# Scores formed twice, the second time transposed, in the attention stage of a fused attention, mixture-of-experts and rational-layer kernel

**Profile.** How to read it: one execution, slowest core, us unless ns; L and a number is a source line. 1 busy time by engine, 2 the same in 40 slices (tenths; PEclk the granted TensorE clock), 3 DMA queues, 4 the chain that set the end, 5 groups by cost and what they waited for, 6 DMA issues and landing times.

```text
span 1166.6 us, 21183 instructions
## 1 busy us (share of the span) xinstructions
PE 1110.7 (95%) x6070; PEld 923.7 (79%) x6072; DVE 789.0 (68%) x1240; ACT 609.6 (52%) x1370; POOL 174.8 (15%) x201
## 2 busy tenths in 40 slices
PE   7999999935899999999999999999999999999998
PEld 4888888823788888888877788888888888888886
DVE  2578888887652521222224999988888898888986
ACT  2456666713342422222214766776776766766764
POOL 2033200036222311222122451000000000000000
PEclk8589999967899999999999999999999999999999
DMA  8367765442435111111124100200200200100000
GB/s 164 93 146 186 166 150 148 102 167 81 153 126 188 42 39 45 44 42 39 37 100 146 37 1 1 72 0 0 72 0 0 72 0 0 54 0 0 37 1 37
DMA packets 121709, 81.25 MB, mean 70 GB/s; under 512 B 99470, under 2 KB 100206, under 8 KB 121680
## 3 DMA queue, kind: packets, MB, share of 16 engines
q1 hardware_dynamic: 116416, 64.64, 19.7%
q0 software_dynamic: 5264, 16.26, 4.8%
HBM read 62.78 MB, written 19.40 MB: 70 GB/s over the span
## 4 chain that ended last, share of the span: by engine, by line
PE 90%; DVE 5%; SPq 2%; DMA 2%; issue 1%; ACT 0%; DVEq 0%; POOL 0%; POOLq 0%
PE ps L1551 7%; PE ps L1553 7%; PE ps L1552 7%; PE ps L1537 7%; PE ps L1539 7%; PE ps L1538 7%; PE ps L1308 6%; PE ps L1464 4%; PE ps L1466 4%; PE ps L1465 4%; PE ps L1443 4%; PE ps L1445 4%; PE ps L1444 4%; PE ps L1327 4%; PE ps L1347 2%; PE ps L1317 2%
## 5 line engine op out<-in xcount | busy, mean ns | idle before, releaser
L1551 PE MATMUL ps<-wout_hi,gT_hi 128*128 128x512 f32 x384 | 151.5, 394 | 2.1 <-DVE gT_lo L1214 2.1
L1553 PE MATMUL ps<-wout_hi,gT_lo 128*128 128x512 f32 x384 | 149.7, 390 | 0.0
L1552 PE MATMUL ps<-wout_lo,gT_hi 128*128 128x512 f32 x384 | 149.5, 389 | 0.0
L833 ACT ACTIVATE den<-ps 128x512 f32<-128x512 f32 x96 | 57.5, 598 | 159.0 <-PE ps L1539 159.0
L1537 PE MATMUL ps<-x2T_hi,win_hi 128*128 (+1 forms) x336 | 130.9, 390 | 0.9 <-DVE num L1193 0.9
L1539 PE MATMUL ps<-x2T_hi,win_lo 128*128 (+1 forms) x336 | 130.8, 389 | 0.0
L1538 PE MATMUL ps<-x2T_lo,win_hi 128*128 (+1 forms) x336 | 130.7, 389 | 0.0
L727 ACT ACTIVATE probs<-masked,negmax 96x128 f32<-96x128 f32 x256 | 99.1, 388 | 16.6 <-DVE negmax L916 16.6
L1087 DVE TENSOR_TENSOR xT_lo<-ps,xT_hi 128x512 fp32r<-128x512 f32 x27 | 18.6, 690 | 118.3 <-ACT xT_hi L771 118.3
L1187 DVE TENSOR_TENSOR num<-num,ps 128x512 f32<-128x512 f32 x96 | 65.8, 685 | 44.3 <-ACT num L834 44.2
L778 ACT ACTIVATE hT_hi<-ps 128x512 fp32r<-128x512 f32 x52 | 30.8, 597 | 116.3 <-PE ps L1453 66.1
(11 more groups left out here) (198 smaller groups left out, 2454.6 us busy)
## 6 DMA issues: line engine op xcount, KB each, us to landing
w_raw<-moe_w SPq DMA_DIRECT2D x32, 512.0 KB, 6.1
k_in<-k SPq DMA_DIRECT2D x32, 240.0 KB
v_in<-v SPq DMA_DIRECT2D x32, 240.0 KB
q_in<-q SPq DMA_DIRECT2D x32, 192.0 KB
x_rows<-x_sb SPq DMA_DIRECT2D x32, 192.0 KB, 3.0
out<-out_sb SPq DMA_DIRECT2D x24, 256.0 KB, 2.1
x_raw<-y_rows SPq DMA_DIRECT2D x22, 256.0 KB, 2.7
wout_raw<-moe_w_out SPq DMA_DIRECT2D x4, 1024.0 KB, 7.8
```

Of the source, the lines that this page charges most:

```text
L1551: mm(bank, gT_hi[:, gs, tok], wout_hi[:, f, :], start=f == 0, stop=False, skip_group_check=True)
L1552: mm(bank, gT_hi[:, gs, tok], wout_lo[:, f, :], start=False, stop=False, skip_group_check=True)
L1553: last = mm(bank, gT_lo[:, gs, tok], wout_hi[:, f, :], start=False, stop=f == FD - 1, skip_group_check=True)
```

**Old kernel.**

| | before |
|---|---|
| time, median of 3 runs | 1161.02 us (1155.84 to 1170.66) |
| profiled execution's own time | 1168.43 us |
| its span | 1166.6 us |
| TensorE busy | 1110.7 us (95%) |
| VectorE busy | 789.0 us (68%) |
| ScalarE busy | 609.6 us (52%) |
| mean granted TensorE clock | 0.962 |
| data moved by DMA | 81.25 MB in 121709 packets, 99470 of them under 512 B |

**Task.**

```python
# attention, in chunks of 32 queries: 4 batches, 8 heads, 768 positions, 64 wide
for c in range(nc):
    l_start, r_end = max(0, c_start - 16), min(S, c_end + 8)
    k_full = concat([mem_k, k[:, :, l_start:r_end]])      # 8 memory keys and a window
    v_full = concat([mem_v, v[:, :, l_start:r_end]])
    scores = scale * matmul(q_c, k_full.T)
    a = exp(scores - max(scores))
    out[:, :, c] = matmul(a / (sum(a) + 1e-9), v_full)
# mixture of experts: each of 3072 tokens (512 wide) goes to its one best of 8 experts
logits = x @ w_gate + modality_bias[modality_id]
# out[token] = gate * relu(x @ w1[e]) @ w2[e]
# rational layer: h = x @ w_in; P(h) / Q(h) @ w_out, 2048 wide inside
```

**Patch.**

- The host lays queries and keys out already transposed, with one contiguous row per partition and block, and values with a column of ones behind each head; four buffers of each are kept. The 120 keys of a block stay as they are.
- The mask and the shift by the maximum are added by products over 19 rows: rows 0 to 15 hold the negated maxima of 8 heads as two bf16 parts, rows 16 to 18 select the chunk.
- Scores are formed once as queries by keys, for the maxima alone, and once as keys by queries; the exponential is taken of the latter, four heads at a time, straight into the form that the product with the values takes. Sums of probabilities come from the column of ones.
- The gate's product has tokens in its output's rows, so that the logits need no transpose.
- The loops over the blocks are unrolled.

The diff, cut to its core (most of the removed lines stand in the kernel above):

```diff
-WARM_UP = 12
-FILL = (4, 4)
+WARM_UP = 16
+FILL = {-1: 6, 0: 6}
+QK_SLOTS, V_SLOTS, X_SLOTS = 4, 4, 4
+KINDS = 3
+AUG = 2 * HEADS + CPB
...
+def selectors():
+    sel = np.zeros((AUG, KINDS, HEADS, KEYS), np.float32)
+    for at in range(HEADS):
+        sel[at, :, at, :] = 1
+        sel[HEADS + at, :, at, :] = 1
+    for kind, j in enumerate((0, 1, BPS - 1)):
+        w = window_start(j)
+        for c in range(CPB):
+            first = j * QB + c * CHUNK
+            lo, hi = max(0, first - LEFT), min(SEQ, first + CHUNK + RIGHT)
+            sel[2 * HEADS + c, kind, :, NMEM:] = NEG
+            sel[2 * HEADS + c, kind, :, NMEM + lo - w:NMEM + hi - w] = 0
+    small = np.zeros((P, 2 * QB), np.float32)
+    for c in range(CPB):
+        small[2 * HEADS + c, c * CHUNK:(c + 1) * CHUNK] = 1
+    small[:QB, QB:] = np.eye(QB)
+    return bf16_bits(sel.reshape(AUG, -1)), bf16_bits(small)
...
+        load_qk(0)
+        sp.dma_start(small[:, :], small_bits.bitcast(BF16)).then_inc(small_in_a, 16)
+        sp.dma_start(sel[0:AUG, :, :, :].rearrange("p w h k -> p (w h k)"), sel_bits.bitcast(BF16)).then_inc(sel_in, 16)
+        load_qk(1)
+        load_v(0)
+        load_qk(2)
         sp.dma_start(ident[:, :], consts[:, 0:P]).then_inc(ident_in, 16)
...
         sp.dma_start(wg[:, :, :], w_gate.rearrange("(c p) e -> p c e", p=P)).then_inc(wg_in, 16)
...
+        load_v(1)
+        load_qk(3)
+        load_v(2)
+        for n in range(NB):
+            if n + QK_SLOTS < NB:
+                load_qk(n + QK_SLOTS)
+            store_x(n)
+            if n + V_SLOTS - 1 < NB:
+                load_v(n + V_SLOTS - 1)
...
+        def nmT_evac(n):
+            act.wait_ge(nmT_done, n + 1)
+            if n < 2:
+                act.wait_ge(aug_set, n + 1)
+            nc.scalar.activation(aug[0:2 * HEADS, n % 2, :], ps[0:2 * HEADS, PL, NMT], ACT.Copy).then_inc(nmT_out, 1)
+        def exps(n):
+            if n >= 2:
                 act.wait_ge(pv_done, n - 1)
...
+            for half in range(2):
+                act.wait_ge(st_done, 2 * n + half + 1)
+                nc.scalar.activation(pT[:, n % 2, half * HH:(half + 1) * HH, :], ps[:, PST0 + half, 0:HH * QB], ACT.Exp,
+                                     scale=float(DH) ** -0.5).then_inc(exp_done, 1)
...
+        def xTg_evac(n):
+            act.wait_ge(xTg_done, n + 1)
+            if n >= 2:
+                act.wait_ge(gate_done, n - 1)
+            nc.scalar.activation(xTg[:, n % 2, :, :], ps[:, PX, 0:DC * QB], ACT.Copy).then_inc(xTg_out, 1)
+        for n in range(-1, NB):
+            if is_block(n + 1):
+                nmT_evac(n + 1)
+                exps(n + 1)
+            if is_block(n):
+                xTg_evac(n)
...
+        def maxima(n):
+            for half in range(2):
+                dve.wait_ge(s_done, 2 * n + half + 1)
+                V.tensor_reduce(negmax[:, half * HH:(half + 1) * HH], ps[0:QB, PS0 + half, :].rearrange("p (h k) -> p h k", h=HH),
+                                AX.X, ALU.max, negate=True).then_inc(negmax_done, 1)
+            dve.wait_ge(negmax_done, 2 * n + 2)
+            if n >= 1:
+                dve.wait_ge(nmT_done, n)
+            V.tensor_copy(nm[:, 0, :], negmax[:, :]).then_inc(nm_done, 1)
+            dve.wait_ge(nm_done, 2 * n + 1)
+            V.tensor_tensor(nm[:, 1, :], negmax[:, :], nm[:, 0, :], ALU.subtract).then_inc(nm_done, 1)
+        def normalise(n):
+            heads = [QB, 2, HH, DH]
+            pv = ps[0:QB, PV0:PV0 + 2, 0:HH * VW].rearrange("p b (h d) -> p b h d", d=VW)
+            by_head = rden[:, n % 2, :].rearrange("p (b h) -> p b h", b=2)
+            dve.wait_ge(pv_done, n + 1)
+            V.tensor_scalar(by_head, pv[:, :, :, DH], 1e-9, None, ALU.add).then_inc(den_step, 1)
             dve.wait_ge(den_step, 2 * n + 1)
...
+            V.reciprocal(rden[:, n % 2, :], rden[:, n % 2, :]).then_inc(den_step, 1)
             dve.wait_ge(den_step, 2 * n + 2)
...
+            if n >= X_SLOTS:
+                dve.wait_ge(x_stored[n % X_SLOTS], 16 * (n // X_SLOTS))
+                dve.wait_ge(xTg_done, n - X_SLOTS + 1)
+            V.tensor_tensor(x_sb[:, n % X_SLOTS, :].rearrange("p (b h d) -> p b h d", b=2, h=HH), pv[:, :, :, 0:DH],
+                            by_head.rearrange("p b (h o) -> p b h o", o=1).to_broadcast(heads), ALU.mult).then_inc(x_done, 1)
+        for n in range(-2, NB):
+            if is_block(n):
+                normalise(n)
+            if is_block(n + 2):
+                maxima(n + 2)
...
+        def mask_to_scores(n):
+            if n == 0:
+                pe.wait_ge(sel_in, 16)
+                pe.wait_ge(small_in_a, 16)
+            if n >= 1:
+                pe.wait_ge(nm_done, 2 * n)
+                mm(ps[0:QB, PS0 + half, :], small[0:AUG, 0:QB], sel[0:AUG, kind_of(n), 0:HH, :].rearrange("p h k -> p (h k)"),
+                   start=True, stop=False, skip_group_check=True)
+        def scores(n):
+            pe.wait_ge(qk_inn[n % QK_SLOTS], 16 * (n // QK_SLOTS) + 16)
+            for i in range(HEADS):
+                ins = mm(ps[0:QB, PS0 + i % 2, (i // 2) * KEYS:(i // 2 + 1) * KEYS], qT(n, i), kT(n, i),
+                         start=False, stop=True, skip_group_check=True)
+                if i >= HEADS - 2:
+                    ins.then_inc(s_done, 1)
+        def scores_T(n):
+            for i in range(HEADS):
+                mm(ps[:, PST0 + i % 2, (i // 2) * QB:(i // 2 + 1) * QB], kT(n, i), qT(n, i),
+                   start=i < 2, stop=False, skip_group_check=True)
+        def negmax_T(n):
+            pe.wait_ge(nm_done, 2 * n + 2)
+            if n >= 1:
+                pe.wait_ge(nmT_out, n)
+            mm(ps[0:2 * HEADS, PL, NMT], nm[:, :, :].rearrange("p v h -> p (v h)"), small[0:QB, QB:2 * QB],
+               start=True, stop=True, skip_group_check=True).then_inc(nmT_done, 1)
+        def shift_scores_T(n):
+            pe.wait_ge(nmT_out, n + 1)
+            for half in range(2):
+                for i in range(HH):
+                    last = mm(ps[:, PST0 + half, i * QB:(i + 1) * QB], sel[0:AUG, kind_of(n), half * HH + i, :], aug[0:AUG, n % 2, :],
+                              start=False, stop=True, skip_group_check=True)
+                last.then_inc(st_done, 1)
+        def pv(n):
+            pe.wait_ge(v_inn[n % V_SLOTS], 16 * (n // V_SLOTS) + 16)
+            if n >= 1:
+            for half in range(2):
+                pe.wait_ge(exp_done, 2 * n + half + 1)
+                for i in range(HH):
+                    h = 2 * i + half
+                    last = mm(ps[0:QB, PV0 + h // HH, (h % HH) * VW:(h % HH + 1) * VW], pT[:, n % 2, half * HH + i, :],
+                              v_in[:, n % V_SLOTS, h, :], start=True, stop=True, skip_group_check=True)
+        def x_transposes(n):
+            if n == 0:
+                pe.wait_ge(ident_in, 16)
+            if n >= 1:
+                last = T(ps[:, PX, c * QB:(c + 1) * QB], x_sb[:, n % X_SLOTS, c * P:(c + 1) * P], ident[0:QB, 0:QB])
+            if n == 0:
+                pe.wait_ge(wg_in, 16)
...
-                last = mm(ps[0:E, PQ, HH * QB:(HH + 1) * QB], wg[:, c, :], xTg[:, c, :], start=c == 0, stop=c == DC - 1)
+                last = mm(ps[0:QB, PL, n * E:(n + 1) * E], xTg[:, n % 2, c, :], wg[:, c, :], start=c == 0, stop=c == DC - 1,
+                          skip_group_check=True)
...
+        products_of_zeros(WARM_UP)
+        for n in range(-2, NB + 1):
+            products_of_zeros(FILL.get(n, 0))
+            if is_block(n):
+                pv(n)
+            if is_block(n + 1):
+                negmax_T(n + 1)
+            if is_block(n + 2):
+                mask_to_scores(n + 2)
+                scores(n + 2)
+            if is_block(n + 1):
+                scores_T(n + 1)
+                shift_scores_T(n + 1)
+            if is_block(n):
+                x_transposes(n)
+            if is_block(n - 1):
+                gate_products(n - 1)
...
+def queries_and_keys(q, k, mem_k):
+    qb = q.reshape(BATCH, HH, 2, BPS, QB, DH).transpose(0, 3, 2, 5, 1, 4).reshape(NB, P, HH * QB)
+    kb = windows(k, mem_k).reshape(BATCH, BPS, HH, 2, KEYS, DH).transpose(0, 1, 3, 5, 2, 4).reshape(NB, P, HH * KEYS)
+    return np.ascontiguousarray(np.concatenate([qb, kb], axis=2))
```

More of the change, by code:

```diff
@@ L34 @@
 BPS = SEQ // QB
+VW = DH + 1
 NB = BATCH * BPS
@@ L55, with kind_of @@
 NEG = -1e30
-WARM_UP = 12
-FILL = (4, 4)
+WARM_UP = 16
[3 more added lines that the diff above has]
+AUG = 2 * HEADS + CPB
 WARM_ROWS = (28, 7)
 WARM_AGAIN = (11, 4)
+QKW = HH * (QB + KEYS)
 def window_start(j):
     return min(max(j * QB - LEFT, 0), SEQ - WIN)
+def kind_of(n):
+    return 0 if n % BPS == 0 else KINDS - 1 if n % BPS == BPS - 1 else 1
 CONST_COLS = [("ident", P), ("iota_slot", P), ("tok_parts", 2 * NB), ("tile_start", E * (N // P)), ("iota_tile", TCOLS), ("e_minus8", E),
@@ L102, in constants, with bf16_bits, attention_moe_rational @@
     put("before_block", bb.transpose(1, 0, 2).reshape(P, -1))
```

(262 more changed lines are left out.)

21 lines of the change are left out of this document (removed).

**After the run.** Change in run time: -3.0%.

The changed kernel takes 1124.59 us in the median of four runs (1123.14 to 1128.39), beside 1158.43 us for the kernel before (1153.73 to 1170.66): a ratio of 0.9697, 95% interval 0.9616 to 0.9778, 33.8 us less. The profiled execution of 1123.14 us has a span of 1121.3 us. (One number ahead of the prediction was given wrongly: a block has 128 keys, 120 of them of its window.)

A forecast was written before the change was run, and what follows sets the result against it. TensorE, without idle time, was taken to bound the attention stage. Savings of 24 us from the blocks, 12 from an earlier start and 10 from the clock sum to 46 us, giving 1115 us, range 1088 to 1160.

The forecast's parts named there:

- the overlap: Attention stage, both sets of scores: neighbours on alternating row halves and banks run together, 2.08 + 1.52 us becoming about 2.0.
- The block: Attention stage on TensorE: one block falls from 6.24 to 5.5 us, 24 us less over 32 blocks.
- transposes removed: Per attention block: transposes of queries, keys and probabilities disappear, saving 1.25 and 0.34 us, together 1.59 us.
- the second scores: Per attention block: another set of scores, 16 products of 96 columns, adds 1.52 us.
- masks and shift: Per attention block: two mask products of 512 columns add 0.5 us, eight narrow shift products another 0.5 us.
- the transposed maxima: Per attention block: transposing the maxima adds 0.1 us.
- the gate: Per attention block: the gate's products become narrower, saving 0.2 us.
- The start: Before and early in the attention stage: 12 us from earlier loads plus 10 us from the clock.
- an earlier first block: Start of the attention stage: loads in long rows let block 0 start near 10 us, not 22.9, saving 12 us.
- the low clock: TensorE at half clock to about 66 us costs roughly 17 us, of which 10 us were counted as won.
- The rival: Attention stage: thin products with short waits keep the clock at 0.50, near 10 us a block, about 1250 us; slower 0.12.
- The prediction's other estimate: Whole kernel: if neighbouring products do not run together, at full clock, the time stays near 1161 us.

**Why the prediction was right, and where its sum was off.**

**The main cause.** The kernel became faster because TensorE, which has no idle time in the attention stage, needs 5.55 us for a block instead of 6.24: 32 x 0.69 = 22 of the 33.8 us. It can, although the scores are now formed twice, because neighbouring heads use different halves of the array's rows and run side by side: both sets together take 1.92 us, where one set took 2.08 us before. With every head on one half of the rows, and nothing else changed in number or shape, one set took 1.83 us instead of 0.95 at the same clock. The kernel then took 1382.91 us, 19% more than the kernel before, the larger part of it by a lost clock (below). The banks alternated in both of these kernels, so different banks alone do not bring the overlap; whether it needs them too was not tested.

The Trainium skill, page "TensorE: Matmul & The Clock Gate", section "Part 3: Packing small matmuls — row/col tiling", says that small products placed on different tiles of the array run concurrently in it. The traces agree for the two halves of the rows: 1.83 against 0.95 us, 1.93 times, and neighbours that start 6 or 7 ns apart.

**The block was predicted well.** The prediction put it at 5.5 us, from 1.59 us of transposes removed, 1.52 us for the second scores, 0.5 us each for masks and shift, 0.1 for the transposed maxima, 0.2 off the gate, and both sets of scores at about 2.0 us if they overlapped. Measured were 0.56 for the masks, 0.44 for the shift, 0.14 for the maxima, 0.61 instead of 0.76 for the gate, and 1.92 us for both sets. The products with the values, which the sum left as they were, took 1.41 us instead of 1.33. The one step that no row had shown, the overlap, was called likely, and it was true. It does not need strict alternation: with four heads on one half and then four on the other, the groups still overlapped where they met, and the block took 6.26 us.

**The start was sized too high.** The prediction gave it 12 us for an earlier first block and 10 us for the low clock, 22 of its 46 us; 33.8 - 22 leaves about 12 us. Two steps failed. First, it counted from 22.9 us, when the stall for the keys ended; but TensorE had been at work on the first two blocks since 8.8 us, and only the stall of some 5 us was to be won. The new kernel has a stall of its own, 3.9 us for the table of masks, and starts its block 0 at 12.2 us rather than 10. Second, the low clock to 66 us belonged to the one execution profiled; in another it ended at 28 us. With the constants and four other small inputs loaded from GpSimd's queue instead of the queue of the keys, the kernel before has neither stall nor low clock there, and took 1145.7 instead of 1153.2 us. So the start is worth about 7.5 us; that and the block make about 30 us, and some 4 us are not assigned, less than the 7 us by which the medians of the kernel before differ between sets of runs. Against that kernel without a stall the changed one ends its attention stage 21.3 us earlier, about what the blocks alone make (22 us): its own start is no better than a start without a stall.

**The rival is real, but alternation keeps it away.** The strongest way to slower was that thin products hold the clock at half speed through the stage, near 10 us a block. With all heads on one half that happened: the granted clock was 0.50 (1.2 GHz) from 11 to 31.6 us, 1.00 (2.4 GHz) for 7 us, and 0.50 again from 38.5 to 448 us, though TensorE was busy 408 of these 409.5 us, so without the short waits that the prediction supposed; the block took 13.58 us. With heads ordered by halves one execution of four took 1274.98 us at a mean clock of 0.866, where the others had 0.972 to 0.979; no trace of it was kept, so it is open whether it lost the clock in the same stage. With alternating heads the clock is 1.00 in the stage after the first 17 us. The prediction's other estimate, that without overlap the time stays near 1161 us, was too mild: without overlap the two sets of scores took 1.83 and 1.85 us at full clock, which makes the block about 7.3 us and the kernel about 1124.6 + 32 x 1.77 = 1181 us (an estimate); the lost clock adds the other 202 us. What in the products makes the clock fall was not isolated.

**The narrow rows do not carry the gain.** With the products of mask and shift run over all 128 rows instead of 19, the block took 5.43 us and the kernel 1119.94 us, 4.7 us less than the changed kernel. Their time goes by their 512 and 96 columns.

**What to carry to other kernels.**

Products over 64 rows took about half the time (0.95 against 1.83 us) when neighbours lay on different halves of the rows, in kernels where neighbours also lay in different banks, so work that seems doubled can be cheaper than transposes; put a price on it from neighbours that differ in their half, not from four on the same one. Where a profile shows a long stretch of low clock, profile the kernel again before counting on its return. And see what the queue of the critical loads has ahead of it: five loads put on another queue gave the kernel before 7.5 us, and its times a range of 3.6 us instead of 17.6.

**What was not expected of the hardware.**

- A full TensorE is no guarantee of the full clock: with all scores on one half of the rows it rose to 1.00 at 31.6 us and fell back to 0.50 at 38.5, with TensorE busy 1.99 of the 2 us before 38, and stayed there for some 400 us of work with almost no gap.
- Fewer rows made a block slower: behind shift products over 19 rows the four transposes took 0.48 us in the chain, behind products over 128 rows 0.35 us. The Trainium skill, page "TensorEngine Tiling (Array Packing)", section "Key Properties", says that a change of tiling mode drains TensorE. The traces agree at this place, with 0.13 us, if products over 19 rows run in another mode than the transposes, which no trace here shows. Not every such change showed a price: from the transposed maxima (96 rows) to the masks it is 0.14 us with masks over 19 rows and over 128 alike.
- After much the same stall the same kernel got its clock back at 28 us in one execution and at 66 us in another.
